# A causal convolution and two MLPs in one kernel: trailing output tiles, the turn of the output and the first blocks' x are placed anew

**Profiler page.** How to read it: one execution, slowest core, us unless ns; L and a number is a source line. 1 busy time by engine, 2 the same in 40 slices (tenths; PEclk the granted TensorE clock), 3 DMA queues, 4 the chain that set the end, 5 groups by cost and what they waited for, 6 DMA issues and landing times.

```text
span 2512.9 us, 54540 instructions
## 1 busy us (share of the span) xinstructions
PE 2406.7 (96%) x20868; PEld 1956.5 (78%) x20868; DVE 1839.2 (73%) x3556; ACT 1153.2 (46%) x2332; POOL 133.3 (5%) x140
## 2 busy tenths in 40 slices
PE   5999999999999999999999999999999999999997
PEld 3777777877778777778777787777787777877886
DVE  7777777777777777777777777777777777777654
ACT  3444444444444444444444444444444444444444
POOL 0000000000000000000000000000000000000000
PEclk9999999999999999999999999999999999999999
DMA  4211111111111111111111111111111111111101
GB/s 109 72 33 35 44 46 29 44 24 43 44 30 43 34 33 44 46 29 44 27 40 44 32 41 36 31 44 46 29 44 27 40 44 33 40 38 29 39 24 30
DMA packets 98846, 99.40 MB, mean 40 GB/s; under 512 B 7680, under 2 KB 84992, under 8 KB 98816
## 3 DMA queue, kind: packets, MB, share of 16 engines
q1 hardware_dynamic: 98800, 98.99, 16.0%
q10 hardware_dynamic: 16, 0.00, 0.0%
HBM read 19.27 MB, written 12.58 MB: 13 GB/s over the span
## 4 chain that ended last, share of the span: by engine, by line
PE 87%; DVE 7%; issue 3%; ACT 3%; DMA 1%; SPq 0%; DVEq 0%; POOL 0%; ACTq 0%
PE hp L369 49%; PE acc L415 21%; PE acc L420 14%; DVE hid_t L674 2%; ACT act_t L552 2%; PE hp L370 1%; DVE lo L688 1%; DVE hid_t L678 1%; DVE y L722 1%; PE acc L416 1%; DVE y L731 1%; ACT act_t L555 1%; DVE xT L708 1%; PE acc L421 1%; DMA xs<-xs 0%
## 5 line engine op out<-in xcount | busy, mean ns | idle before, releaser
L369 PE MATMUL hp<-xs,w 64*128 64x512 f32 x5760 | 1424.3, 390 | 40.4 <-DMA xs<-y_rest 24.7
L370 PE MATMUL hp<-xs,w 64*128 64x512 f32 x5760 | 1424.2, 390 | 0.0
L369 PEld LDWEIGHTS hp<-xs,w 64*128 64x128 f32 x5760 | 1060.8, 185 | 281.6 <-issue 30.6
L370 PEld LDWEIGHTS hp<-xs,w 64*128 64x128 f32 x5760 | 1060.8, 185 | 1.2
L688 DVE TENSOR_TENSOR lo<-hid_t,hi 128x512 fp32r<-128x512 f32 x896 | 612.1, 683 | 0.5
L415 PE MATMUL acc<-hi,wo 64*128 64x512 f32 x1792 | 563.5, 394 | 50.8 <-DVE y L731 50.8
L678 DVE TENSOR_TENSOR hid_t<-act_t 128x512 f32<-128x512 f32 x512 | 352.0, 688 | 312.2 <-ACT act_t L555 310.6
L416 PE MATMUL acc<-hi,wo 64*128 64x512 f32 x1792 | 563.6, 394 | 0.0
L552 ACT ACTIVATE act_t<-hp 128x512 f32<-128x512 f32 x384 | 230.0, 599 | 725.1 <-PE hp L369 724.9
L555 ACT ACTIVATE act_t<-hp 128x512 f32<-128x512 f32 x512 | 307.2, 600 | 502.1 <-PE hp L370 488.4
L674 DVE TENSOR_TENSOR hid_t<-hp,act_t 128x512 f32<-128x512 f32 x384 | 265.1, 690 | 271.4 <-ACT act_t L552 268.4
(11 more groups left out here) (63 smaller groups left out, 1929.8 us busy)
## 6 DMA issues: line engine op xcount, KB each, us to landing
xs<-xs SPq DMA_DIRECT2D x160, 256.0 KB, 3.8
xs<-y_rest SPq DMA_DIRECT2D x128, 128.0 KB, 3.2
xin<-in_x_dram SPq DMA_DIRECT2D x32, 384.0 KB, 4.3
out_dram<-stage SPq DMA_DIRECT2D x32, 384.0 KB, 2.6
moved<-y_parts SPq DMA_DIRECT2D x32, 128.0 KB, 2.2
moved<-z_parts SPq DMA_DIRECT2D x64, 64.0 KB, 2.0
stage<-in_moe_w_out_dram SPq DMA_DIRECT2D x7, 384.0 KB, 3.3
stage<-in_moe_w_in_dram SPq DMA_DIRECT2D x12, 128.0 KB, 2.9
```

Source lines behind the costliest of these rows:

```text
L369: low = pe.matmul(hp[:, 2 * pair, :], w[lower, wk, c], xs[lower, xk, :], start=s, stop=e)
L370: up = pe.matmul(hp[:, 2 * pair + 1, :], w[upper, wk, c], xs[upper, xk, :], start=s, stop=e)
```

**Starting point.**

| | before |
|---|---|
| median time of 3 runs | 2513.41 us (2512.45 to 2515.2) |
| the profiled execution | 2514.64 us, of it a span of 2512.9 us |
| TensorE busy, share of the span | 2406.7 us, 96% |
| VectorE busy | 1839.2 us, 73% |
| ScalarE busy | 1153.2 us, 46% |
| GpSimd busy | 133.3 us, 5% |
| TensorE's granted clock, mean | 0.996 |

**Computes.**

```python
# x (4, 4096, 192), weight (8, 7), w_gate and w_val (192, 1536), w_out1 (1536, 192), w_in2 (192, 2048), w_out2 (2048, 192)
w = softmax(weight, axis=-1)                            # 8 heads of 24 channels, 7 taps
y0[b, s, c] = sum(w[head(c), k] * x_pad[b, s + k, c])   # causal: 6 zeros ahead of each sequence
y1 = (1 / (1 + exp(-(y0 @ w_gate))) * (y0 @ w_val)) @ w_out1
out = square(maximum(y1 @ w_in2, 0)) @ w_out2
```

**Change tried.**

- A gated layer now runs its output tile T1 - LAG1 before the next layer begins, and the two tiles that are left come behind the first input tile of the next layer. ScalarE and VectorE close the layer before at t = 0 and empty its accumulator at t = 2 (before: at t = 4 of a squared layer).
- The squared layer's first pair waits for the last gated product; the pairs of `hp` banks of the tiles behind a turn are swapped.
- The output of a block is turned in one go in place of two, with 4 copies of ScalarE for 8.
- The x of blocks 0 and 1 is turned by TensorE into `acc` and copied by ScalarE. Block 0's x parts go to `xs1`, the last block's y1 parts to `xs0`, which are free then.
- GpSimd subtracts the low parts of the weights (before: VectorE). The first two tiles run slice by slice, as their operands come.
- At the very end, TensorE turns the main part before the rest is added, and VectorE adds the rest.

```diff
         def pair1(t, prev):
-            return 1 if prev and prev[0] == 2 and t == TR1 + 1 else t % 2
+
+            return (t + (1 if prev and prev[0] == 2 and t > TR1 else 0)) % 2
 
         def pair2(p, prev):
-            return 1 if prev[0] == 2 and p == TR2 + 1 else p % 2
+            return (p + (1 if prev[0] == 2 and p > TR2 else 0)) % 2
+
+        def x0_home(j):
+            return xs1 if isinstance(j, int) and j == 0 else xs0
+
+        def x1_home(j):
+            return xs0 if isinstance(j, int) and j == NB - 1 else xs1
...
+            load_x(1)
             spread_x0(0)
-            load_x(1)
...
+            def piece_lo(n):
+                for k, (a, b, h, l) in enumerate(pieces[n][2]):
+                    pool.wait_ge(w_hi, split_upto[n] - len(pieces[n][2]) + k + 1)
+                    nc.gpsimd.tensor_tensor(l, staged(n, a, b), h.bitcast(F32), ALU.subtract).then_inc(w_lo, 1)
...
+            def first_tiles():
+
+                xs = x0_home(0)
+                pe.wait_ge(x0_lo, 1)
+                pe.wait_ge(w_lo, split_upto[0])
+                for t in range(2):
+                    into(t, w1, xs, columns(t), [0])
+                for t in range(2):
+                    if t == 0:
+                        pe.wait_ge(x0_swapped, 32)
+                        pe.wait_ge(w_lo, split_upto[1])
+                    into(t, w1, xs, columns(t), [1])
+                    if t == 0:
+                        pe.wait_ge(x0_spread, 64)
+                        pe.wait_ge(w_lo, split_upto[2])
+                    low, up = into(t, w1, xs, columns(t), [2])
+                    low.then_inc(gate_ready, 1)
+                    up.then_inc(val_ready, 1)
...
-                elif turns and t in (TR1 + 1, TR1 + 2):
+                elif turns and t == TR1 + 1:
                     pe.wait_ge(prod_done, T1 * j + t)
-                elif turns and t == TR1 + 3:
-                    pe.wait_ge(turn_copied, 8 * prev[1] + 8)
-                elif t >= 2 or prev:
+                elif turns and t == TR1 + 2:
+                    pe.wait_ge(turn_copied, 4 * prev[1] + 4)
+                else:
                     pe.wait_ge(prod_done, T1 * j + t - 1)
...
                 if p < 2 and not turns:
-                    pe.wait_ge(prod_done, T1 * prev[1] + T1 - 1 + p)
-                elif turns and p in (TR2 + 1, TR2 + 2):
+                    if p == 0:
+                        pe.wait_ge(prod_done, T1 * prev[1] + T1)
+                elif turns and p == TR2 + 1:
...
+            def turn(j, free):
+
+
+                last = isinstance(j, int) and j == NB - 1
+                a, b = hp[:, 0, :], hp[:, 1, :]
+                pe.wait_ge(*free)
+                if last:
+                    pe.wait_ge(z_added, 2 * j + 2)
+                else:
                     pe.wait_ge(z_rest_done, 2 * j + 2)
                 pe.sem_inc(turn_begun, 1)
-                for n in range(2):
-                    tok, to = columns(2 * k + n), slice(n * R, (n + 1) * R)
-                    pe.transpose(a[:, to], z[lower, tok], ident[lower, lower])
-                    pe.transpose(b[:, to], z[upper, tok], ident[upper, upper])
-                pe.transpose(a[:, P:D], z_blocks[lower, k, 0, :], ident[lower, lower])
-                pe.transpose(b[:, P:D], z_blocks[upper, k, 1, :], ident[upper, upper]).then_inc(turned, 1)
+                for n in range(B):
+                    to = slice(n * R, (n + 1) * R)
+                    pe.transpose(a[:, to], z[lower, columns(n)], ident[lower, lower])
+                    mm = pe.transpose(b[:, to], z[upper, columns(n)], ident[upper, upper])
+                if last:
+                    mm.then_inc(turned, 1)
+                    a, b = hp[:, 2, :], hp[:, 3, :]
+                    pe.wait_ge(z_rest_done, 2 * j + 2)
+                    pe.sem_inc(turn_begun, 1)
+                for g in range(B // 2):
+                    to = slice((B + g) * R, (B + g + 1) * R)
+                    pe.transpose(a[:, to], z_blocks[lower, g, 0, :], ident[lower, lower])
+                    mm = pe.transpose(b[:, to], z_blocks[upper, g, 1, :], ident[upper, upper])
+                mm.then_inc(turned, 1 if last else 2)
...
+            def turn_x(j):
+
+                pe.wait_ge(x_loaded, 32 * (j + 1))
+                pe.sem_inc(turn_begun, 1)
+                for n in range(B):
+                    pe.transpose(acc[:, 2 * j, columns(n)], xin_main[:, n, :], ident[:])
+                for g in range(B // 2):
+                    mm = pe.transpose(acc[:, 2 * j + 1, columns(g)], xin_rest[:, 2 * g:2 * g + 2, :].rearrange("p h d -> p (h d)"), ident[:])
+                mm.then_inc(x_turned, 1)
...
             def trailing(prev):
+
                 if prev is None:
                     return []
-                o, n, lag = (out1, T1, LAG1) if prev[0] == 1 else (out2, T2, 2 * LAG2)
+                o, n, lag = (out1, T1, LAG1 - 1) if prev[0] == 1 else (out2, T2, 2 * LAG2)
                 return [(o, prev[1], t) for t in range(n - lag, n)]
+
+            def some_of(rest_):
+                for _ in range(min(2, len(rest_))):
+                    o, pj, pt = rest_.pop(0)
+                    o(pj, pt)
 
             def gated(j, prev):
                 rest_ = trailing(prev)
-                if prev and prev[0] == 1:
-                    for o, pj, pt in rest_:
-                        o(pj, pt)
-                    rest_ = []
                 for t in range(T1):
-                    in1(j, t, prev)
-                    for _ in range(min(2, len(rest_))):
-                        o, pj, pt = rest_.pop(0)
-                        o(pj, pt)
+                    if prev is None and t < 2:
+                        if t == 0:
+                            first_tiles()
+                    else:
+                        in1(j, t, prev)
+                    some_of(rest_)
                     if t >= LAG1:
                         out1(j, t - LAG1, prev)
                     if prev and prev[0] == 2 and t == TR1:
-                        turn(prev[1], 0, 0, (prod_done, T1 * j + t))
-                    if prev and prev[0] == 2 and t == TR1 + 1:
-                        turn(prev[1], 1, 0, (turn_copied, 8 * prev[1] + 4))
+                        turn(prev[1], (prod_done, T1 * j + t))
+                out1(j, T1 - LAG1, prev)
...
+            def xT_copy(j):
+
+                act.wait_ge(x_turned, j + 1)
+                if j:
+                    act.wait_ge(halo_ready, j + 1)
+                for n, (g0, g1) in enumerate(((0, B), (B, G))):
+                    act.copy(xT[:, g0:g1, HALO:HALO + P], acc[:, 2 * j + n, 0:(g1 - g0) * P].rearrange(
+                        "p (g s) -> p g s", s=P)).then_inc(xT_copied, 1)
+
             def x0_round(j):
-                act.wait_ge(conv_step, TAPS * (j + 1))
-                if not (isinstance(j, int) and j == 0):
+                first = isinstance(j, int) and j == 0
+                act.wait_ge(conv_step, K if first else TAPS * (j + 1))
+                if isinstance(j, int) and j == 1:
+                    act.wait_ge(x0_spread, 64)
+                elif not first:
...
             def squared(j, prev, load_next=True):
                 for t in range(T2):
-                    if t == 0 and prev[0] == 2:
+                    if t == 0:
                         last_of(prev)
-                        x1_round(j)
-                        z_copy(prev[1])
-                    if t == 4 and prev[0] == 1:
-                        y1_copy(prev[1])
-                    if t in (2 * TR2 + 2, 2 * TR2 + 4) and prev[0] == 2:
-                        turn_copy(prev[1], t // 2 - TR2 - 1, 0)
...
+                    if t == 2:
+                        evacuate(prev)
+                    if t == 2 * TR2 + 2 and prev[0] == 2:
+                        turn_copy(prev[1])
+                    if t == 8 and prev[0] == 1:
+                        if load_next:
+                            x0_round(j + 2)
+                        else:
+                            x1_round(j + 1)
...
+            def first_conv():
+                dve.wait_ge(xT_copied, 1)
+                for k in range(K):
+                    tap(0, 0, k, k)
+                dve.wait_ge(xT_copied, 2)
+                for k in range(K):
+                    tap(0, 1, k, K + k)
+                    if k == 1:
+                        x0_low(0)
+                x0_rest_low(0)
...
+                    if prev is None:
+                        if t < K:
+                            conv_tap(j + 1, t)
+                        if t == K:
+                            keep_halo(j + 1)
...
+            def add_last_z_rest():
+                dve.wait_ge(z_crossed, 32 * NB)
+                for half, of in enumerate((lower, upper)):
+                    v = z_blocks[of, :, half, :]
+                    dve.tensor_tensor(v, v, z_moved[of, :, :], ALU.add).then_inc(z_rest_done, 1)
```

(170 more changed lines are left out.)

127 lines of the change are left out of this document (60 added, 67 removed).

**Outcome.** New time over old: 0.9633, so faster.

The changed kernel takes 2421.53 us (median of 4 runs, 2419.44 to 2423.06) against 2513.49 us for the kernel before, measured with it: a ratio of 0.9633, 95% interval 0.9616 to 0.965, so 92.0 us less. The profiled execution's span is 2419.5 us, 93.4 us less than before.

What follows compares the result with a forecast made beforehand. TensorE was taken as the limit, idle once per block at the gated-to-squared border. Savings of 50 + 5 + 9 + 5.5 + 6 + 3 + 3 = 82 us gave 2431 us, 8 times in 10 between 2418 and 2456.

Steps and rivals of the forecast that it cites:

- The wait of 50.8 us would go: At gated-to-squared borders, TensorE's 31 waits of 1.64 us each for VectorE's addition would vanish, counted 50 us.
- Why it would go: Two trailing tiles behind the first input tile, and copying two activation tiles earlier, let the copy start about 3.2 us earlier.
- One turn per block saves one switch: At each block's output turn, a single turn saves one switch, estimated 0.1 to 0.2 us of 31, 5 us.
- The start: Before and in the first layers: 9 us for spread x, 5.5 us for block 1's x, 6 us of VectorE's work.
- The 9 us: TensorE's 24.7 us wait for the first spread x shortens by 9 us; two thirds of two tiles run ahead.
- The wait of 5.5 us for the x of block 1: From 72 to 80 us TensorE is busy 2.51 us; a home of its own for that x gains 5.5 us.
- the 6 us: In the first layer, some 6 us of VectorE's work go too.
- The end: Half of the last turn, begun at 2508.01, done ahead: 3 us; border of the last two squared layers: 3 us more.
- The border of the last two squared layers: Near the kernel's end, this border gives 3 us more.
- The other side: Squared layer's first tile waits for the last gated product, 2 us lost at each of 31 borders; slower given 0.02.
- The other fear: GpSimd's slow low parts hold up the first two layers, 25 us lost at the start; slower given 0.02.
- the slow case: With 2 us lost at each of 31 borders and 25 us at the start, 2519 us; slower given 0.02.

**Why the prediction was right.**

The forecast was 2431 us, and 2421.5 us were measured. The main step held, though half of its reason did not; the turns and the end were mis-sized, and the step on the start failed.

**The main cause.** The kernel before lost 1.9 us of TensorE's time at each of 31 borders, where the squared layer's first output tile waited for the gated layer's accumulator to be emptied. The change took all of it away: with the emptying moved two tiles of activation earlier and nothing else, the kernel before took 2462.4 us and not 2514.7. That is 52.3 us of the 92.0, 1.69 us in a block. Turning the output once per block is worth another 0.53 us of a block: with two turns put back the changed kernel took 2437.0 us. Of a block's 2.49 us, 2.49 - 1.69 - 0.53 = 0.27 us are left. No run takes them alone, but a row has them: with the emptying done early in the old order, the second output tile was still late and slow to start by 0.26 us, and with the tiles moved it is not.

**The wait of 50.8 us would go (counted 50 us).** Right, and 10.8 us short: the recorded wait leaves out that TensorE comes back slower (a first matmul of 0.50 us where 0.39 is the rule) and the late second tile. The two parts of the border give (1.69 + 0.27) x 31 = 60.8 us. The stretch that was to show TensorE busy "over the rest of a block", 74.21 of 76 us, holds one of the waits itself (1049.43 to 1051.09); between two waits it was busy 71.07 of 71.20 us, so the wait was all that a block had to give at this place.

**Why it would go.** Half right. I put the gain on both halves of the edit and began with the tiles: two trailing tiles behind the first input tile, so that the copy can start 3.2 us earlier. The tiles are the minor half. With the tiles moved and the emptying left at its old place the wait grew to 2.84 us and the kernel took 2568.4 us. In the old order the third trailing tile was over at about 970.7, ScalarE's copy ran from 971.56 to 972.65 behind a tile of its own, and VectorE's addition came only at 973.67, behind its queue of tiles. The hold-up lay in where the copy and the addition stood in the programs of ScalarE and VectorE; that can be read from the trace of before, and I did not read it there.

**One turn per block saves one switch, 0.1 to 0.2 us (counted 5 us).** Too small by a factor of three: 0.53 us in a block, 16.4 us in 31. The prediction named no row for the estimate. In the trace of before a turn sits between matmuls that start at 1019.00 and 1019.64, 0.64 us apart where 0.23 is the rule; this row would have given about 0.4 us. The next matmul starts 0.34 us later, which adds 0.1.

**The start (counted 9 + 5.5 + 6 = 20.5 us).** This is the step that failed. Of the 13.0 us saved up to the first turn of the output (it came at 175.3 us before and at 162.3 after), 1.96 us are one border, so the start gave 11.0 us.

In the sum I priced GpSimd's subtractions of the low parts at nothing. Beside them six multiply-adds (taps) of VectorE's convolution, 0.76 us each alone, rose to as much as 2.19 us, 8.96 us for the six. Later two taps took 4.28 us (1.14 us in the kernel where VectorE subtracts the low parts). With the low parts back on VectorE the kernel took 2415.5 us: moving them to GpSimd cost 6.05 us, 5.1 of them before the first turn (157.2 us and not 162.3).

The 9 us were for an earlier first layer. The last slice of the first tiles began at 26.5 us, where the kernel before began its first tile at 30.2, and nine pairs of matmuls, about 2.1 us, were done by then: 5.8 us. With the low parts on VectorE it began at 23.1, which makes 9.2 us. So the 9 us were there, and GpSimd's share of the work took 3.4 of them. (Half of the first two tiles runs ahead of the spread x, 9 of 18 pairs of matmuls, and not two thirds.)

The other two terms, 11.5 us, gave 5.2 us, and 6.9 us with the low parts on VectorE. The wait of 5.5 us for the x of block 1, which ended at 80.0, is gone: from 72 to 80 us TensorE is busy 7.87 us, where it was 2.51. But the changed kernel now waits 2.77 us for a product, up to 85.3, and 2.43 us with the low parts on VectorE. ScalarE's activation stood behind two roundings of weights that had waited for their DMA:

```profile
81.36 0.62 ACT L596 CAST w<-stage 128x512 fp32r<-128x512 f32 x1 [4.03 <-DMA stage<-in_moe_w_in_dram]
83.33 0.62 ACT L596 CAST w<-stage 128x512 fp32r<-128x512 f32 x1 [1.35 <-DMA stage<-in_moe_w_in_dram]
```

And the 6 us were counted for work taken off VectorE, while TensorE had waited only 3.0 us for VectorE's products in the whole kernel before. How the miss divides between these two terms no run shows. The trace of the start is also uncertain by 1 to 2 us: with two turns put back, an edit that leaves the start alone, the first turn came at 160.7 us and not at 162.3.

The first taps beside GpSimd's subtractions one by one (start us, duration):

```profile
8.31 0.76 DVE y L815
...
9.10 2.19 DVE y L815
...
11.32 2.18 DVE y L815
13.53 2.18 DVE y L815
15.73 0.76 DVE y L815
```

```profile
8.77 1.96 POOL L358 TENSOR_TENSOR w<-stage,w 128x768 fp32r<-128x768 f32 x1 [5.35 <-ACT w L596]
10.70 2.25 POOL L358 TENSOR_TENSOR w<-stage,w 128x768 fp32r<-128x768 f32 x1
12.90 2.25 POOL L358 TENSOR_TENSOR w<-stage,w 128x768 fp32r<-128x768 f32 x1
```

Each slow tap began while a subtraction ran and ended 0.55 us after that subtraction: at 11.28, 13.49 and 15.70 against 10.73, 12.94 and 15.15. The Trainium skill, in SBUF — State Buffer, section "SBUF: two separate sides", says that VectorE (with two SBUF inputs) and GpSimd share a pair of ports as an exclusive lock, held for a whole instruction while "the other fully blocks"; by that rule the trace agrees, 2.18 us beside 0.76 us. It agrees in the other direction too: a product with one of its inputs in PSUM, begun at 31.62 inside a subtraction of GpSimd (31.17 to 33.02), took 0.69 us, as it does alone.

**The end (counted 3 + 3 us).** The last output matmul to the end fell from 11.7 to 10.1 us, 1.5 us and not 3. The border of the last two squared layers gave more than 3: of the 6.9 us between the thirtieth turn and the last output matmul, 1.96 us are the ordinary border and 1.06 us two second turns, and 3.9 us are left. There the kernel before stood still for 3.59 us from one matmul's start to the next (2460.52 to 2464.11), and the next nine pairs of matmuls started about 0.42 us apart.

**The other side.** I feared that the squared layer's first tile would wait for the last gated product. No trace shows it: in the changed kernel TensorE waits twice for products, 5.3 us in all, both times in the first 90 us. The other fear, GpSimd's slow low parts, was real and cost 6 us, not 25. (By its own terms the slow case was 2431 + 62 + 25 = 2518 us, and the sum of the forecast was 81.5 us, rounded up to 82.)

The sum of measured terms is 60.8 + 16.4 + 11.0 + 3.9 + 1.5 = 93.6 us, against 93.4 us between the spans. That they meet is no proof, since 0.27 us of each block is what the other terms left. I forecast 82: 10.8 us too little at the borders, 11.4 too little for the turns, 9.5 too much at the start. The forecast of 2431 us lay 9.5 us off because two misses of opposite sign met, not because each term was right. That it came so near is in part luck.

**What to carry to other kernels.**

When TensorE waits for an accumulator to be emptied, look first at what ScalarE and VectorE do between the last matmul of the old sum and the copy: moving two calls up their programs was worth 52 us of 2515. Then make an interruption of the matmul stream once and not twice, and price it from the start of the matmul ahead of it to the start of the one behind it. Before giving an idle GpSimd work that reads SBUF, look at what VectorE does at that time: an engine that is 5% busy is not free if it holds up the one that is on the path.

**What the runs showed of the hardware.**

A wait of TensorE can cost more than itself. In the kernel before, after idle times of 1.66 us, the granted clock stayed 1.00 and the pairs of matmuls soon ran 0.23 us apart. In the kernel with the tiles moved and the late emptying, idle times of 2.84 us were followed by about 3 or 6 us of matmuls at a granted clock of 0.50, 0.43 us apart. That kernel took 147 us more than the changed one, (2568.4 - 2421.5) / 31 = 4.7 us for each border, of which the gap in front of the first output matmul is 3.0 us. The rest, about 1.7 us, is mostly the low clock.

The length of a wait alone did not decide this. After the changed kernel's idle time of 2.77 us, up to 85.29, the clock stayed at 1.00 (first line). With the low parts on VectorE it was 0.50 after an idle time of 2.43 us, up to 78.36 (second line). And after an idle time of 2.56 us, up to 38.43, it was 0.50 in the changed kernel (third line), and after one of 2.57 us at the same place it was 1.00 in the kernel with two turns (fourth line):

```profile
85.30:89.00 3.70, 3.70 (x32) 3.05 (x34) 3.54 (x7) 3.60 (x9) 3.45 (x5) 1.00 0.53 161
79.50:82.50 3.00, 3.00 (x18) 2.36 (x16) 2.90 (x7) 1.81 (x5) 0.00 (x0) 0.50 0.29 93
39.80:43.00 3.20, 3.20 (x18) 2.54 (x16) 3.16 (x7) 1.36 (x3) 0.00 (x0) 0.50 0.08 29
39.00:44.00 5.00, 5.00 (x44) 4.12 (x46) 5.00 (x9) 3.17 (x7) 0.96 (x1) 1.00 0.18 52
```

A VectorE instruction with two SBUF inputs that begins while GpSimd subtracts in SBUF ends after GpSimd's instruction: 2.2 us and not 0.76 for a tap that began 0.33 us into one, but 1.34 us and not 0.68 for a subtraction begun later in one (32.23, GpSimd done at 33.02). And when GpSimd's work was only shifted by 4.3 us, the stretched instructions were others and the kernel took the same time, 2422.3 us against 2421.5.
